# Whole fp32 products instead of split ones in the first two score steps of every pair of heads

### What is the reference?

```python
scores = cap * tanh(q @ k.T / sqrt(64) / cap)      # q, k: (4, 12, 448, 64), fp32
attn = exp(scores) / sum(exp(scores))              # per row
x = (attn @ v).transpose(0, 2, 1, 3).reshape(1792, 768)
h = maximum(maximum(x @ w1, x @ w2), x @ w3) @ w_out
out = (silu(h @ w_gate) * (h @ w_val)) @ w_out2    # d_ff 1536
```

### What does the change do?

In every pair, steps 0 and 1 are products of the whole fp32 queries and keys, straight from `qk_raw`. The columns of `qk_in` are put in another order (keys of step 1, keys of step 0, queries, keys of step 2, mixed keys), so that the part that is still split, queries and keys of steps 2 and 3, is one run of 704 columns. The raw buffer is free for the next load only when step 1 is done, and that load is issued later in SyncE's order.

```diff
+KEY_AT = (KEYS, 0, 2 * KEYS + SEQ, 3 * KEYS + SEQ)
+Q_AT = slice(2 * KEYS, 2 * KEYS + SEQ)
-QK_FIRST = SEQ + KEYS
+QK_FIRST = slice(KEYS, 2 * KEYS + SEQ)
 WHOLE_STEPS = 2
-K_SPLIT = SEQ + WHOLE_STEPS * KEYS
+WHOLE_PAIRS = tuple(range(ALL_PAIRS))
...
             def load_qk(g):
                 if g >= 2:
                     sp.wait_ge(qk_split, g)
-                if g == 2:
-                    sp.wait_ge(score_done, WHOLE_STEPS)
+                if g - 2 in WHOLE_PAIRS:
+                    sp.wait_ge(score_done, CH * (g - 2) + WHOLE_STEPS)
...
-                if g + 3 < ALL_PAIRS:
+                if g + 3 < ALL_PAIRS and g + 1 not in WHOLE_PAIRS:
                     load_qk(g + 3)
...
                 for c, j in later_stores(g):
                     store_x(c, j)
+                if g + 3 < ALL_PAIRS and g + 1 in WHOLE_PAIRS:
+                    load_qk(g + 3)
...
             def whole_scores(a):
+                g, c = divmod(a, CH)
                 if a == 0:
                     pe.wait_ge(first_loaded, 16)
+                elif a == 1:
+                    pe.wait_ge(second_loaded, 16)
                 else:
-                    pe.wait_ge(qk_loaded[0], 16)
-                first = SEQ + a * KEYS
+                    pe.wait_ge(qk_loaded[g % 2], 16 * (g // 2 + 1))
+                    pe.wait_ge(tanh_done, a - 1)
                 for h in range(2):
                     rows = slice(h * HEAD_DIM, (h + 1) * HEAD_DIM)
-                    last = nc.tensor.matmul(score_banks(a)[:, h, 0:SEQ], qk_raw[rows, 0, first:first + KEYS],
-                                            qk_raw[rows, 0, 0:SEQ], start=True, stop=True)
+                    last = nc.tensor.matmul(score_banks(a)[:, h, 0:SEQ],
+                                            qk_raw[rows, g % 2, KEY_AT[c]:KEY_AT[c] + KEYS],
+                                            qk_raw[rows, g % 2, Q_AT], start=True, stop=True)
                 last.then_inc(score_done, 1)
 
             def scores(a):
                 g, c = divmod(a, CH)
+                if g in WHOLE_PAIRS and c < WHOLE_STEPS:
+                    whole_scores(a)
+                    return
...
-                split_qk(g, slice(K_SPLIT if g == 0 else 0, QK), g + 2)
+                first = Q_AT.stop if g == 0 else Q_AT.start if g in WHOLE_PAIRS else 0
+                split_qk(g, slice(first, QK), g + 2)
```

More of the change, by code:

```diff
@@ L80 @@
 QK = 2 * SEQ + P - REST
-K_MIXED = SEQ + 3 * KEYS
-QK_FIRST = SEQ + KEYS
+KEY_AT = (KEYS, 0, 2 * KEYS + SEQ, 3 * KEYS + SEQ)
+Q_AT = slice(2 * KEYS, 2 * KEYS + SEQ)
+QK_FIRST = slice(KEYS, 2 * KEYS + SEQ)
 WHOLE_STEPS = 2
-K_SPLIT = SEQ + WHOLE_STEPS * KEYS
+WHOLE_PAIRS = tuple(range(ALL_PAIRS))
 WARM, WARM_COLS = 2, 256
@@ L293, in build @@
         first_loaded = sem("first_loaded")
+        second_loaded = sem("second_loaded")
         warm_ones = sem("warm_ones")
@@ L582, in load_x @@
                              x_store[:, j, :, :].rearrange("c p f -> p c f")).then_inc(x_loaded[j], 16)
-            sp.dma_start(qk_raw[:, 0, 0:QK_FIRST], qk_in[0, :, 0:QK_FIRST]).then_inc(first_loaded, 16)
+            sp.dma_start(qk_raw[:, 0, QK_FIRST], qk_in[0, :, QK_FIRST]).then_inc(first_loaded, 16)
             sp.dma_start(cap[:, :], cap_in).then_inc(cap_loaded, 16)
-            sp.dma_start(qk_raw[:, 0, QK_FIRST:QK], qk_in[0, :, QK_FIRST:QK]).then_inc(qk_loaded[0], 16)
+            sp.dma_start(qk_raw[:, 0, 0:KEYS], qk_in[0, :, 0:KEYS]).then_inc(second_loaded, 16)
+            sp.dma_start(qk_raw[:, 0, Q_AT.stop:QK], qk_in[0, :, Q_AT.stop:QK]).then_inc(qk_loaded[0], 16)
             load_v(0)
@@ L776, in scores @@
                     if c == CH - 1:
-                        last = nc.tensor.matmul(score_banks(a)[:, 0, 0:SEQ], keys[:, g % 2, K_MIXED:QK],
-                                                queries[:, g % 2, 0:SEQ], start=(n == 0), stop=(n == 2))
+                        last = nc.tensor.matmul(score_banks(a)[:, 0, 0:SEQ], keys[:, g % 2, KEY_AT[c]:QK],
+                                                queries[:, g % 2, Q_AT], start=(n == 0), stop=(n == 2))
                         continue
-                    first = SEQ + c * KEYS
                     for h in range(2):
                         rows = slice(h * HEAD_DIM, (h + 1) * HEAD_DIM)
-                        last = nc.tensor.matmul(score_banks(a)[:, h, 0:SEQ], keys[rows, g % 2, first:first + KEYS],
-                                                queries[rows, g % 2, 0:SEQ], start=(n == 0), stop=(n == 2))
+                        last = nc.tensor.matmul(score_banks(a)[:, h, 0:SEQ], keys[rows, g % 2, KEY_AT[c]:KEY_AT[c] + KEYS],
+                                                queries[rows, g % 2, Q_AT], start=(n == 0), stop=(n == 2))
                 last.then_inc(score_done, 1)
@@ L1061, in prepare_qk @@
                     dve.wait_ge(first_loaded, 16)
-                    split_qk(0, slice(0, SEQ), 1)
+                    split_qk(0, Q_AT, 1)
                 dve.wait_ge(qk_loaded[g % 2], 16 * (g // 2 + 1))
@@ L1392 @@
         "w_in": np.ascontiguousarray(np.concatenate(turns)),
-        "qk_in": np.ascontiguousarray(np.concatenate([columns(q), columns(k)[:, :, :3 * KEYS], mixed(k)], axis=2)),
+        "qk_in": np.ascontiguousarray(np.concatenate([columns(k)[:, :, KEYS:2 * KEYS], columns(k)[:, :, :KEYS], columns(q),
+                                                      columns(k)[:, :, 2 * KEYS:3 * KEYS], mixed(k)], axis=2)),
         "v_in": np.ascontiguousarray(values(v)),
```

### What does the profiler show before the change?

The page is one execution under the profiler, slowest core; times in us unless marked ns, Lnnn a source line. Parts: engine busy times, 40 slices in busy tenths (PEclk is TensorE's granted clock), DMA queues, the critical chain, the costliest instruction groups (busy, mean ns, idle before and its releaser), DMA issues.

```text
span 971.0 us, 14738 instructions
## 1 busy us (share of the span) xinstructions
PE 965.4 (99%) x4956; PEld 825.4 (85%) x4956; DVE 716.5 (74%) x927; ACT 530.6 (55%) x950; POOL 651.5 (67%) x604
## 2 busy tenths in 40 slices
PE   9999999999999999999999999999999999999998
PEld 4555555579999999999999999999999999999997
DVE  5999999955765898883378886646589788238884
ACT  7999999934442555544344463434355544335540
POOL 2577779999997677656556497555487664656651
PEclk9999999999999999999999999999999999999999
DMA  8889999988565324336433984333343433643355
GB/s 256 270 287 299 299 304 328 293 287 300 166 216 171 108 82 137 107 97 197 145 111 110 328 275 150 106 108 112 99 115 98 122 107 92 204 144 109 111 155 171
DMA packets 125946, 174.20 MB, mean 179 GB/s; under 512 B 14256, under 2 KB 122800, under 8 KB 125872
## 3 DMA queue, kind: packets, MB, share of 16 engines
q1 hardware_dynamic: 125728, 173.14, 57.5%
q10 hardware_dynamic: 144, 0.11, 0.0%
HBM read 133.79 MB, written 39.42 MB: 178 GB/s over the span
## 4 chain that ended last, share of the span: by engine, by line
PE 99%; ACT 0%; DMA 0%; DVE 0%; issue 0%; DVEq 0%; ACTq 0%
PE acc L872 79%; PE acc L796 13%; PE acc L783 5%; PE acc L777 2%; DMA qk_raw<-qk_in 0%; ACT prob L925 0%; ACT prob L922 0%; PE acc L765 0%; DVE acc L1239 0%; DVE sig L1155 0%; DVE u L1246 0%; DVE sig L1250 0%; DVEq L228 0%; DVEq L1248 0%; ACTq L918 0%
## 5 line engine op out<-in xcount | busy, mean ns | idle before, releaser
L709 POOL TENSOR_TENSOR w_lo<-whole,w_hi 128x384 fp32r<-128x384 f32 x420 | 463.6, 1128 | 240.3 <-ACT w_hi L930 240.1
L872 PE MATMUL acc<-a_hi,w_hi 128*128 128x448 f32 x882 | 322.3, 365 | 0.0
L872 PE MATMUL acc<-a_lo,w_hi 128*128 128x448 f32 x882 | 322.2, 365 | 0.0
L872 PE MATMUL acc<-a_hi,w_lo 128*128 128x448 f32 x882 | 322.2, 365 | 0.0
L930 ACT ACTIVATE w_hi<-whole 128x384 fp32r<-128x384 f32 x420 | 201.6, 516 | 73.8 <-DMA whole<-w_in 39.7
L872 PEld LDWEIGHTS acc<-a_hi,w_hi 128*128 128x128 f32 x882 | 165.6, 188 | 13.8 <-issue 0.7
L872 PEld LDWEIGHTS acc<-a_lo,w_hi 128*128 128x128 f32 x882 | 165.7, 188 | 13.1
L872 PEld LDWEIGHTS acc<-a_hi,w_lo 128*128 128x128 f32 x882 | 165.6, 188 | 13.1
L943 ACT ACTIVATE b_hi<-b_whole 128x448 fp32r<-128x448 f32 x126 | 70.4, 575 | 147.6 <-DVE b_whole L1149 67.5
L796 PE MATMUL acc<-prob,v_one 64*128 64x448 f32 x672 | 138.5, 537 | 0.9 <-ACT prob L925 0.8
L872 PE MATMUL acc<-b_hi,w_hi 128*128 128x448 f32 x378 | 138.1, 365 | 0.0
(11 more groups left out here) (68 smaller groups left out, 1012.5 us busy)
## 6 DMA issues: line engine op xcount, KB each, us to landing
whole<-s_store SPq DMA_DIRECT2D x240, 192.0 KB, 2.4
whole<-w_in SPq DMA_DIRECT2D x180, 192.0 KB, 2.4
raw_w<-w_in SPq DMA_DIRECT2D x24, 768.0 KB, 6.5
s_store<-raw_w SPq DMA_DIRECT2D x24, 768.0 KB, 7.3
qk_raw<-qk_in SPq DMA_DIRECT2D x23, 480.0 KB, 6.1
part_store<-sig SPq DMA_DIRECT2D x24, 224.0 KB, 3.0
sig<-part_store SPq DMA_DIRECT2D x24, 224.0 KB, 3.7
out<-sig SPq DMA_DIRECT2D x23, 224.0 KB, 2.8
```

Source lines behind the costliest of these rows:

```text
L709: nc.gpsimd.tensor_tensor(w_lo[:, n % RING, :], whole[:, n % RING, :], w_hi[:, n % RING, :].bitcast(F32), ALU.subtract).then_inc(w_lo_done, 1)
L872: last = nc.tensor.matmul(bank(q, BANK_OF[i]), w[:, n % RING, cols], m[:, i, c, :], start=(i < 4 and c == 0 and t == 0), stop=(c == KCH - ...
```

### How fast was the old version?

| what | us |
| --- | --- |
| time, median of 3 runs | 972.77 (972.64 to 972.81) |
| the profiled execution | 972.78 |
| its span | 971.0 |
| PE busy | 965.4 |
| VectorE (DVE) busy | 716.5 |
| GpSimd (POOL) busy | 651.5 |
| ScalarE (ACT) busy | 530.6 |
| share of the chain that ended last, PE | 99% |
| of it L872 / L796 / L783 / L777 | 79% / 13% / 5% / 2% |

### What was predicted before the run?

TensorE was taken as the attention stage's bound, busy for all 80.00 us. 0.15 + 0.14 = 0.29 us a pair, times 23, gave 6.7 us, less if handover is partly hidden; taking 6 us, it predicted 978.8 us, range 975.3 to 981.0.

### What happened to the run time?

The kernel now needs 0.7% more time.

The kernel became slower: 979.60 us (979.41 to 979.67) against 972.78 us in runs side by side, a ratio of 1.007 with a 95% interval of 1.006 to 1.008, so 6.8 us more. The span of the profiled execution went from 971.0 to 977.7 us.

A forecast was written before the change was run, and what follows sets the result against it.

The forecast's parts named there:

- The price of a whole step, taken from the value products: TensorE, attention score steps: a whole fp32 step costs 0.75 us like four value-product records; second step from 0.60 to 0.75.
- The handover of 0.2 us stays: First score step behind the 128-row step: keeps its extra 0.2 us when made whole, going from 0.81 to 0.95 us.
- The sum: TensorE's chain in attention: 0.15 + 0.14 = 0.29 us a pair, times 23, 6.7 us; 6 us taken.
- that discount: First score step's handover on TensorE: if part of it is hidden, less than 6.7 us; 6 us taken.
- VectorE's relief is off the chain: VectorE's split per pair: 704 columns instead of 960, 0.48 us less, none of it on TensorE's chain.
- No new wait from the later load: Raw-column load in attention: lands near 111 us, before VectorE turns to it at 113.7, so no new wait.

### Why was the prediction right?

**What cost the time.** TensorE sets the end, and the change gave it more to do. In the trace of the changed kernel the first score step of a pair takes 0.95 us of TensorE's chain instead of 0.81, the second 0.75 instead of 0.60, and a pair 8.37 us instead of 8.07. With the start of the stage 0.2 us earlier (the first step is done sooner), 23 x 0.30 - 0.2 = 6.7 us, and the layers behind the attention begin 6.72 us later (208.31 against 201.59 us). The measured loss is 6.8 us (979.60 against 972.78). Made whole alone, the second step costs 3.4 us (976.16), the first 3.6 us (976.42).

**The price of a whole step, taken from the value products: right.** The prediction took 0.75 us from the kernel's own whole fp32 products of the same shape, and 0.75 us is what the second step took. Three rounds of fp32r products of two heads side by side take 0.60 us; one round of whole products 0.75. The Trainium skill says (FP8 and Floating Point Precision, TensorE Precision Notes) that true fp32 makes four passes through the array. The rows fit that, but not exactly: four passes against three would be 1.33 to 1, and the chain shows 0.75 to 0.60, that is 1.25 to 1. A round of fp32r products costs 0.60 / 3 = 0.20 us, and a quarter of the whole product 0.75 / 4 = 0.19 us.

**The handover of 0.2 us stays: right, and now it is known what it comes with.** The prediction expected that the first step, which follows the one 128-row step, keeps an extra 0.2 us when it is made whole. It did: 0.95 us. With the 128-row step made of 64-row products (the second head's last 64 keys left out of the scores), that step fell from 0.80 to 0.60 us and the one behind it from 0.95 to 0.75, and the kernel took 969.94 us. The handover belongs to the change between 64-row and 128-row products, once in each direction. At each change the next weight load begins only 0.07 or 0.08 us before the products in front of it are done, with 64-row products throughout it begins 0.37 to 0.55 us before; a load takes 0.19 us. So the handover looks like one weight load that nothing hides; that is read from the rows, and no run tested it by itself. The Trainium skill says (TensorE: Matmul & The Clock Gate, Part 3, what overlaps and what doesn't) that a weight load overlaps running matmuls only when their row groups differ. By that rule a load for all rows would wait for the 64-row products in front of it, and the trace agrees at the two changes. It does not agree in the later layers: there 128-row products, each with a weight load of 188 ns, follow every 0.20 us, so their loads do overlap, and the measurement decides.

**The sum: a little low.** The terms gave 0.15 + 0.14 = 0.29 us a pair, 6.7 us. The prediction then took 6 us, for the case that part of the handover is hidden. None is: that discount was the one term of the sum that was off, and without it the sum gives 972.8 + 6.7 = 979.5 us against the measured 979.6.

**VectorE's relief is off the chain: right; its size was read from one split.** The split of 704 instead of 960 columns was put at 0.48 us less a pair, a quarter of a cast and a subtraction of 0.65 + 1.16 us. The means between 20 and 180 us went from 0.65 + 1.47 to 0.54 + 0.98 us, 0.60 us less: the subtraction before often took 1.85 to 1.99 us and not the 1.16 of the one that was read. With the load at its old place the means are 0.74 + 1.14 us, only 0.23 us less (one profile each), so the relief depends on more than the number of columns. VectorE's busy time in 80 us fell from 78.21 to 68.77 (by an estimate 0.60 x 9.6 = 5.7 us of it the shorter splits, and some 2.8 us that 9.6 pairs instead of 9.9 fall into the stretch), and the kernel was slower all the same.

**No new wait from the later load: right for this kernel, but the reason was incomplete.** The prediction compared the release (the end of the second step) with the time at which VectorE turns to the split, in the middle of the stage. There it held: a release at 107.50 us, an issue at 107.58 and at most 5.1 us to landing, ahead of a cast at 114.53. It did not ask what the load now stands behind in SyncE's order. Near the end of the stage it stands behind stores that wait for GpSimd. With all steps split and only release and place of the load changed, the last load was issued at 184.42 us instead of 173.24, step 0 of the last pair waited 1.72 us for its split, the clock fell behind that wait, and the kernel took 977.51 us, 4.7 more than the kernel before. With all steps split, the old place and only the later release it took 974.04. In the changed kernel the late load costs nothing: the last one is issued just as late (183.90 us), but the split is done at 192.7 us, step 0 of that pair runs at 195.64 and needs only the raw columns, and the first split step comes at 201.1. With the load put back to its old place, the later layers begin at the same 208.31 us. The longer period alone already opens enough slack: with only the second step whole, the last split ended at 191.65 us and the first step of that pair, split in that run, began at 193.04 without a wait. So the two costs are not added.

### What carries over to other kernels?

Where TensorE is the bound, price a trade between split and whole products by the passes in the kernel's own rows, not by the work it takes off another engine: here 0.60 us became 0.75 us a step, and 0.60 us a pair of relief on VectorE brought nothing. Look for steps that change the number of rows: one 128-row step among 64-row ones costs 0.2 us going in and 0.2 us coming out, and on TensorE it saves nothing over six 64-row products side by side (0.60 us either way without the handover). What it saves ScalarE, which reads one bank of that step and not two, no run measured. When a transfer is moved in its queue's order, ask what it now stands behind at every phase of the stage, and test it by itself, since a new slack elsewhere can hide its cost.

### What did the runs show of the hardware that was not expected?

- Three 128-row products take 0.80 us between 64-row ones, the six 64-row products that replace them, two side by side, 0.60 us, and the whole step behind them falls from 0.95 to 0.75 us.
- One idle time of TensorE of 1.72 us, late in the attention stage, cost about as much again: from about 192 to 195 us the granted clock was 0.50, the lower level of 1.2 GHz instead of 2.4, and work of 0.81 + 2.25 us took 1.44 + 3.35 us. TensorE had been busy without a gap from 180 to 190 us, just before it. An idle time of 0.79 us in the same execution was followed by no such fall.
- The first weight load behind a change between 64-row and 128-row products begins 0.07 or 0.08 us before the products in front of it are done; between products of one kind, 0.37 to 0.55 us before.
- A split step that follows six value products takes 0.62 us if the step ahead of those was whole, and 0.60 us if it was split; two hundredths of a microsecond that no row explains.
